# Reordered value loads, first-product copies, slot loads and x mixing in an attention and two-layer kernel

### Which function is being tuned?

```python
# q, k, v: (4, 8, 576, 64) f32; x after attention: 2304 tokens x 512
scores = scale * np.matmul(q, k.transpose(0, 1, 3, 2))
thresh = np.max(scores, axis=-1, keepdims=True) - tau
scores = np.where(scores >= thresh, scores, -1000000000.0)
attn = np.exp(scores - max); attn = attn / (sum + 1e-09)
x = attn @ v                      # heads joined to (2304, 512)
...
h = x @ w_in;  g = h * tanh(softplus(h));  x = g @ w_out      # layer 1, 512 -> 2048 -> 512
h = x @ w_in2; g = h * clip(h + 3, 0, 6) / 6; out = g @ w_out2  # layer 2
```

### What was edited?

Four orders are changed; no instruction's size is.

1. SyncE, attention: the load of an iteration's first pair of values stands right behind the first head load, ahead of the store of the mixed output weights and ahead of the second head load; the store is split in two, for the high and the low part.
2. ScalarE, up phase: the copy of a quad's first product (`keep_first`) stands ahead of the rounding of the next quad's weights.
3. SyncE, last quad of a round: the loads of the down phase's slots 0 to 5 stand ahead of the stores of mixed weights; the load of raw input weights goes one quad later, and the high part's store and the next output weights' load stand behind slot 12 when they fall in the last quad.
4. VectorE and ScalarE, down phase: the four mixes of the next round's x move from slots 6 to 9 to slots 25 to 30, their roundings from slots 12 to 36 to mostly 27 to 38, their low parts from slots 25 to 51 to slots 40 to 54 with the seventh in the next round's first quad. The x products are rounded in a new order, and `mix_t4` is spread over slots 34 to 44.

```diff
             for it in range(1, ITS):
                 load_head(it, 0)
                 if it > 1:
-                    store_prep_out(0, it - 2)
+                    load_values(it - 1, 0)
+                    store_prep_high(0, it - 2)
+                    store_prep_low(0, it - 2)
                 load_head(it, 1)
                 if it > 1:
                     load_prep_in(0, it - 1)
                     load_prep_out(0, it - 1)
-                    load_values(it - 1, 0)
...
                 for q in range(QUADS):
                     unit, part = divmod(QUADS * r + q, SPANS)
-                    if part == 0 and 1 <= unit < LATE_UNITS + 1:
-                        store_prep_in(*late_unit(unit - 1))
+                    if q == QUADS - 1:
+
+                        for s in range(0, MIXES - 1, 2):
+                            load_slots(r, s)
                     if part == 2 and unit < LATE_UNITS:
-                        store_prep_out(*late_unit(unit))
+                        store_prep_low(*late_unit(unit))
                     if q + 2 < QUADS:
                         load_raw(r, q + 2)
-                    if part == 0 and 1 <= unit < LATE_UNITS:
+                    if part == 0 and 1 <= unit <= LATE_UNITS:
+                        store_prep_in(*late_unit(unit - 1))
+                    if part == 1 and 1 <= unit < LATE_UNITS:
                         load_prep_in(*late_unit(unit))
-                    if part == 2 and unit + 1 < LATE_UNITS:
-                        load_prep_out(*late_unit(unit + 1))
+                    if q < QUADS - 1:
+                        if part == 1 and unit < LATE_UNITS:
+                            store_prep_high(*late_unit(unit))
+                        if part == 2 and unit + 1 < LATE_UNITS:
+                            load_prep_out(*late_unit(unit + 1))
...
-                for s in range(0, SLOTS, 2):
+                for s in range(MIXES - 1, SLOTS, 2):
                     load_slots(r, s)
...
+                    keep_first(r, q)
                     if q + 1 < QUADS:
                         round_w(r, q + 1, 0)
                     else:
                         for s in range(3):
                             round_g(r, s)
-                    keep_first(r, q)
...
-                    if r + 1 < ROUNDS and s % 4 == 0 and 12 <= s <= 36:
-                        round_x(r + 1, (s - 12) // 4)
+                    if r + 1 < ROUNDS and s in ROUND_X_AT:        # 12, 27, 29, 31, 33, 36, 38
+                        round_x(r + 1, X_ORDER[ROUND_X_AT.index(s)])
...
                 for s in range(G_RING, SLOTS):
                     m, j = divmod(s, QUADS)
                     rest_g(r, s)
-                    if nxt and s in (6, 7, 8, 9):
-                        mix_x(r + 1, s - 6)
...
-                    if m == S4_B22:
-                        mix_t4(r, j)
-                    if nxt and s in (25, 27, 33, 35, 39, 49, 51):
-                        rest_x(r + 1, (25, 27, 33, 35, 39, 49, 51).index(s))
+                    if s in MIX_T4_AT:                            # 34, 35, 36, 38, 39, 41, 43, 44
+                        mix_t4(r, MIX_T4_AT.index(s))
+                    if more and s in MIX_X_AT:                    # 25, 26, 28, 30
+                        mix_x(r + 1, MIX_X_AT.index(s))
+                    if more and s in REST_X_AT:                   # 40, 45, 48, 49, 51, 54
+                        rest_x(r + 1, X_ORDER[REST_X_AT.index(s)])
```

More of the change, by code:

```diff
@@ L298, in g_slot @@
             return t[:, s % G_RING, :]
[L301 to L308, removed]
         def group(r, q):
@@ L318, in attention_and_layers @@
         CHAIN_OF = (0, 1, 2, 3, 0, 1, 3)
+        X_ORDER = (A11_B11, S1_T1, S3_T3, S2_T2, A22_T4, A12_B21, S4_B22)
+        X_MIXES = X_ORDER[1:5]
         UP_ORDER = (A11_B11, S2_T2, S1_T1, S3_T3, A12_B21, S4_B22, A22_T4)
@@ L396, in store_prep_in, with store_prep_high, store_prep_low @@
                 sp.dma_start(w_in_mix[layer][u, :, :], prep_in[:, :, :].rearrange("p m n -> p (m n)")).then_inc(prep_in_stored, 16)
-            def store_prep_out(layer, u):
+            def store_prep_high(layer, u):
+                sp.wait_ge(prep_out_rounded, QUADS * layer + u + 1)
+                dst = w_out_mix[layer][:, u, :, :].rearrange("m p (h n) -> p m h n", h=2)
+                sp.dma_start(dst[:, :, 0, :], f32(prep_high[:, :, :])).then_inc(prep_out_stored, 16)
+            def store_prep_low(layer, u):
                 sp.wait_ge(prep_out_split, QUADS * layer + u + 1)
                 dst = w_out_mix[layer][:, u, :, :].rearrange("m p (h n) -> p m h n", h=2)
-                sp.dma_start(dst[:, :, 0, :], f32(prep_high[:, :, :])).then_inc(prep_out_stored, 16)
                 sp.dma_start(dst[:, :, 1, :], f32(prep_low[:, :, :])).then_inc(prep_out_stored, 16)
@@ L408, in load_raw @@
                 sp.wait_ge(prep_in_stored, 16 * (QUADS * layer_of(r) + q + 1))
-                after(sp, w_low_by_pool, lows_by_pool(quad - 1))
-                after(sp, w_low_by_dve, lows_by_dve(quad - 1))
+                after(sp, w_low_ready, MIXES * (quad - 1))
                 sp.dma_start(raw[q % 2][:, :, :].rearrange("p m n -> p (m n)"), w_in_mix[layer_of(r)][q, :, :]).then_inc(raw_loaded[q % 2], 16)
@@ L442, in _ @@
                     load_values(it - 1, 1)
-            store_prep_out(0, ITS - 2)
+            load_values(ITS - 1, 0)
+            store_prep_high(0, ITS - 2)
+            store_prep_low(0, ITS - 2)
             load_prep_in(0, ITS - 1)
             load_prep_out(0, ITS - 1)
-            for b in range(PAIRS_IT):
-                load_values(ITS - 1, b)
+            load_values(ITS - 1, 1)
             load_raw(0, 0)
@@ L472, in store_block @@
                     sp.dma_start(rows, y_block(r, b).rearrange("p (t d) -> p t d", d=DW)).then_inc(stored, 16)
-                for s in range(0, SLOTS, 2):
+                for s in range(MIXES - 1, SLOTS, 2):
                     load_slots(r, s)
+                    if s == RING - 2:
+                        if part == 1 and unit < LATE_UNITS:
+                            store_prep_high(*late_unit(unit))
+                        if part == 2 and unit + 1 < LATE_UNITS:
+                            load_prep_out(*late_unit(unit + 1))
                     if r + 1 < ROUNDS and s in (6, 10):
@@ L606, in up @@
                 quad, slot = QUADS * r + q, slots_before(r) + MIXES * q + m
[L607 to L610, removed]
+                pe.wait_ge(w_low_ready, MIXES * quad + m + 1)
                 if q == 0:
-                    pe.wait_ge(x_low_ready, MIXES * r + m + 1)
+                    pe.wait_ge(x_low_ready, MIXES * r + X_ORDER.index(m) + 1)
                 if m == 0 and q >= 2:
@@ L771, in round_x @@
             def round_x(r, m):
-                mixes = (S3_T3, S2_T2, A22_T4, S1_T1)
-                if m in mixes:
-                    act.wait_ge(x_mixed, 4 * r + mixes.index(m) + 1)
+                if m in X_MIXES:
+                    act.wait_ge(x_mixed, 4 * r + X_MIXES.index(m) + 1)
                 elif 0 < r < SPANS:
@@ L858, in _ @@
                     if it == ITS - 2 and s in (8, 10, 12, 16):
-                        round_x(0, (8, 10, 12, 16).index(s))
+                        round_x(0, X_ORDER[(8, 10, 12, 16).index(s)])
                     if it == ITS - 1 and s in (4, 6, 8):
-                        round_x(0, 4 + (4, 6, 8).index(s))
+                        round_x(0, X_ORDER[4 + (4, 6, 8).index(s)])
                     if it == ITS - 1 and s == 16:
@@ L880, in _ @@
             gate(0, 0, B12)
+            ROUND_X_AT = (12, 27, 29, 31, 33, 36, 38)
             for r in range(ROUNDS):
@@ L998, in mix_x @@
                 after(dve, x_mixed, 4 * r + n)
-                m, a, b, op = ((S3_T3, x_block(r, B22), x_block(r, B12), ALU.subtract),
+                m, a, b, op = ((S1_T1, x_block(r, B12), x_block(r, B11), ALU.subtract),
+                               (S3_T3, x_block(r, B22), x_block(r, B12), ALU.subtract),
                                (S2_T2, x_mix[:, S3_T3, :, :], x_block(r, B11), ALU.add),
-                               (A22_T4, x_block(r, B21), x_mix[:, S2_T2, :, :], ALU.subtract),
-                               (S1_T1, x_block(r, B12), x_block(r, B11), ALU.subtract))[n]
+                               (A22_T4, x_block(r, B21), x_mix[:, S2_T2, :, :], ALU.subtract))[n]
                 nc.vector.tensor_tensor(x_mix[:, m, :, :], a, b, op).then_inc(x_mixed, 1)
             def rest_x(r, m):
-                dve.wait_ge(x_high_ready, MIXES * r + m + 1)
+                dve.wait_ge(x_high_ready, MIXES * r + X_ORDER.index(m) + 1)
                 dve.wait_ge(x_mixed, 4 * r + 4)
@@ L1011, in rest_x @@
                 nc.vector.tensor_tensor(x_low[:, m, :, :], src, f32(x_high[:, m, :, :]), ALU.subtract).then_inc(x_low_ready, 1)
[L1013 to L1018, removed]
             def add_u(r, q):
@@ L1140, in _ @@
             scale_mixed(PAIRS - 1, 1)
```

(38 more changed lines are left out.)

8 lines of the change are left out of this document (3 added, 5 removed).

### What does the profiler show before the change?

The page is one execution under the profiler, slowest core; times in us unless marked ns, Lnnn a source line. Parts: engine busy times, 40 slices in busy tenths (PEclk is TensorE's granted clock), DMA queues, the critical chain, the costliest instruction groups (busy, mean ns, idle before and its releaser), DMA issues.

```text
span 1114.8 us, 19752 instructions
## 1 busy us (share of the span) xinstructions
PE 1044.8 (94%) x6856; PEld 928.9 (83%) x6856; DVE 855.3 (77%) x1684; ACT 664.5 (60%) x1225; POOL 538.0 (48%) x555
## 2 busy tenths in 40 slices
PE   6989889889998999999799997998999999999998
PEld 5666666666665889999799987997999999999998
DVE  7868667777783779958796777968798688957885
ACT  5858667778785457555465554654565556545543
POOL 7795686878983560067203760056401770057300
PEclk9989899999999999999999998999999999999999
DMA  6264562653652669757894779835675438733574
GB/s 187 87 212 124 152 201 76 204 166 122 186 165 90 207 221 373 265 187 236 284 339 142 237 241 344 281 135 198 219 254 198 142 117 289 258 128 132 181 246 159
DMA packets 135730, 222.54 MB, mean 200 GB/s; under 512 B 9168, under 2 KB 76240, under 8 KB 135632
## 3 DMA queue, kind: packets, MB, share of 16 engines
q1 hardware_dynamic: 135632, 221.29, 59.2%
HBM read 172.49 MB, written 48.76 MB: 198 GB/s over the span
## 4 chain that ended last, share of the span: by engine, by line
PE 61%; DMA 7%; POOL 7%; ACT 6%; DVE 6%; issue 5%; SPq 5%; DVEq 0%; ACTq 0%; POOLq 0%
PE banks L631 7%; PE banks L633 6%; PE banks L632 6%; PE banks L672 5%; PE banks L674 5%; PE banks L673 5%; PE banks L666 5%; PE banks L667 5%; PE banks L668 5%; PE banks L566 4%; DMA raw<-w_in_mix 3%; PE banks L513 3%; POOL prep_low L1267 3%; POOL ring L1291 2%; DMA values<-v 2%
## 5 line engine op out<-in xcount | busy, mean ns | idle before, releaser
L1291 POOL TENSOR_TENSOR ring<-raw,ring 128x256 fp32r<-128x256 f32 x336 | 274.9, 854 | 431.5 <-ACT ring L799 431.5
L631 PE MATMUL banks<-x_high,ring 128*128 128x384 f32 x672 | 229.1, 341 | 21.6 <-ACT first_kept L811 10.1
L633 PE MATMUL banks<-x_high,ring 128*128 128x384 f32 x672 | 225.5, 336 | 0.0
L632 PE MATMUL banks<-x_low,ring 128*128 128x384 f32 x672 | 225.3, 335 | 0.0
L970 DVE TENSOR_REDUCE neg_max<-banks 128x1 f32<-128x576 f32 x144 | 108.2, 751 | 77.2 <-PE banks L513 76.7
L631 PEld LDWEIGHTS banks<-x_high,ring 128*128 128x128 f32 x672 | 126.3, 188 | 36.4 <-issue 27.6
L666 PE MATMUL banks<-ring,g_high 128*128 128x256 f32 x504 | 143.0, 284 | 1.1 <-DVE g_low L1089 1.1
L667 PE MATMUL banks<-ring,g_high 128*128 128x256 f32 x504 | 142.8, 283 | 0.0
L668 PE MATMUL banks<-ring,g_low 128*128 128x256 f32 x504 | 142.8, 283 | 0.0
L633 PEld LDWEIGHTS banks<-x_high,ring 128*128 128x128 f32 x672 | 126.5, 188 | 0.0
L632 PEld LDWEIGHTS banks<-x_low,ring 128*128 128x128 f32 x672 | 126.4, 188 | 0.0
(11 more groups left out here) (99 smaller groups left out, 2233.5 us busy)
## 6 DMA issues: line engine op xcount, KB each, us to landing
ring<-w_out_mix SPq DMA_DIRECT2D x168, 512.0 KB, 4.4
raw<-w_in_mix SPq DMA_DIRECT2D x48, 896.0 KB, 6.4
w_in_mix<-prep_in SPq DMA_DIRECT2D x16, 896.0 KB, 4.4
w_out_mix<-prep_high SPq DMA_DIRECT2D x16, 896.0 KB, 4.3
w_out_mix<-prep_low SPq DMA_DIRECT2D x16, 896.0 KB, 7.2
q_raw<-qT SPq DMA_DIRECT2D x64, 144.0 KB, 3.0
k_raw<-kT SPq DMA_DIRECT2D x64, 144.0 KB, 2.9
prep_in<-w_in SPq DMA_DIRECT2D x64, 128.0 KB, 3.0
```

The costliest lines, as they stand in the source:

```text
L631: nc.tensor.matmul(dst, w[:, 0, cols], high, start=(t == 0 and m < 4), stop=False, skip_group_check=True)
L632: nc.tensor.matmul(dst, w[:, 0, cols], low, start=False, stop=False, skip_group_check=True)
L633: mm = nc.tensor.matmul(dst, w[:, 1, cols], high, start=False, stop=(t == KH - 1), skip_group_check=True)
L1291: nc.gpsimd.tensor_tensor(ring_slot(slot)[:, 1, :], raw[q % 2][:, m, :], f32(ring_slot(slot)[:, 0, :]), ALU.subtract).then_inc(w_low_by_po ...
```

### How long did it take before?

| | before |
|---|---|
| time, median of 3 | 1115.96 us |
| profiled execution: time / span | 1116.65 us / 1114.8 us |
| TensorE busy | 1044.8 us (94%) |
| VectorE busy | 855.3 us (77%) |
| ScalarE busy | 664.5 us (60%) |
| GpSimd busy | 538.0 us (48%) |
| 16 DMA engines, HBM traffic | 59.2% of the span, 198 GB/s |
| mean granted TensorE clock | 0.985 |

### Faster or slower?

Faster: a run takes 4.2% less time than it did.

The changed kernel took 1069.85 us, the median of 4 runs (1066.08 to 1073.17), beside 1116.14 us for the kernel before; the ratio is 0.9583, with a 95% interval of 0.9539 to 0.9627. Measured again beside other runs of the kernel before, it took 1068.76 us (ratio 0.9560, 0.9531 to 0.9589).

The account below looks back on a forecast made before the run. The prediction took TensorE, busy 94% of the span, to bound the kernel, so only its idle time could be won. It summed 13 + 9 + 7 - 5 = 24 us, giving 1116 - 24 = 1092 us, range 1083 to 1102.

Parts of the forecast that it names:

- the values: Attention: values' load issued about 10 us earlier removes TensorE's waits; 13 of 16.6 us counted, the threshold loop taking some back.
- the slot loads: Round ends: six slots requested ahead of stores and mixed-weight loads; 9 us counted of 10.8 us in 2 waits.
- the copy: Up phase: first product's copy ahead of the weight rounding; 7 us counted of 10.1 us in 13 waits.
- -5 for VectorE: Down phase: four x mixes moved into a half holding x's low parts, about 3.5 us more there; 5 us charged.
- First failed step: Whole sum: gains taken as TensorE's idle time in waits, with no term for the granted clock.
- The other side: Down phases: VectorE falls behind in each second half, 6 us a round, 30 us in five; about 1117 or 1120 us; slower 0.03.

### Why was the prediction too low in its gain?

The forecast was 13 us for the values, 9 for the slot loads, 7 for the copy and -5 for VectorE, 24 us in all. The kernel got 46 us faster because TensorE stood idle for 32 us less and did the rest of its work faster: in the profiled pair its busy time fell by 18 us with the same 6856 matmuls, 14 of them because TensorE's granted clock stood at half (1.2 instead of 2.4 GHz) for 5.4 us instead of 34.2. Two steps of the sum failed, of about equal size: it put the clock at nothing, and it charged 5 us for VectorE's edit, which gained.

**First failed step: a wait of TensorE was counted once, and it can cost twice.** The sum took idle times from the profile and nothing for the clock. But the granted clock fell to 1.2 GHz inside the longer waits and stayed there after them. Before, half clock stood in three of the attention's iterations, which took 44.4 us, beside 41.4 for the next one without; in the changed kernel the same three took 38.7 us. That is 3 x 3.0 = 9 us in the attention, and about 3.5 us where two down phases begin. With eight added products in place of the wait and the load as late as before, the clock stayed at 1.00 in those iterations. How much the clock cost differs from execution to execution: by the mean granted clock of 11 executions before (0.985) and 9 of the changed kernel (0.995), and 0.9 us for each 0.001, it is some 9 us of the 46, an estimate, and 14 us in the profiled pair, where the changed kernel's execution was its fastest. The profile's line of the granted clock showed it before the change, with an 8 in two slices of the attention and one in the rounds, and I passed over it. The Trainium skill, "TensorE: Matmul & The Clock Gate", section "HAM oscillation — how this bites in real kernels", describes such a case: TensorE's wait for a DMA lets the clock fall, and the matmuls after it start slow. The trace agrees, with 0.50 granted from 73.8 us on, in a wait that ended at 74.8 us; but not every such wait did it here.

**Second failed step: VectorE's edit, forecast a loss of 5 us, measured a gain of 7.5 us.** With the edit (the late mixes of x and all that goes with them) undone, the changed kernel took 1077.31 us. This is the step whose sign was wrong, and 12 us of the error. I judged the down phase by VectorE's mean load, 60.4 of 70 us, in a window that held all of it and 9 us of the next up phase, and did not ask where in it the load had been. And I had not noticed that the diff also moves VectorE's first three low parts of g behind the adds of the last quad. With those alone put back the changed kernel took 1074.97 us, 5.1 us more (the intervals overlap), and TensorE waited 9.7 us in 6 for VectorE's second add instead of 1.0. That leaves 2.3 us, within the noise, for the late mixes and the rest of the edit: they cost nothing, where 5 us were charged. In the kernel before, moving the low parts with the mixes left early gained nothing (about 1.4 us off each up phase of layer 2, about as much onto its first two down phases).

**Values, forecast 13 us, measured 16.5 (undone in the changed kernel, 1086.32 us) to 18 (alone in the kernel before, 1099.69 us).** The mechanism was right: the load no longer stood behind GpSimd's low part and eight other DMA issues, and was issued some 14 us earlier in its iteration, where 10 were forecast. Of 16.6 us of waits 13.4 came back, as forecast, since the wait for ScalarE's `probsT` grew by 3.2 us (in the iterations of 41.1 and 41.3 us, where ScalarE waited for GpSimd). The clock made up the rest.

**Slot loads, forecast 9 us, measured 17 (alone, 1100.13 us) to 18 (undone, 1087.73 us).** The term was sized by the slot waits alone (10.8 to 3.1 us with this edit alone, 7.7 us). The same reordering brought the raw input weights earlier: ScalarE's 4.8 us of waits for them vanished, and 5.4 us of TensorE's waits for the first product's copy went too. The clock after the two slot waits is the rest, some 4 us.

**Copy ahead of the rounding, forecast 7 us, measured 6.4 when put back (1076.23 us) and 2.5 when applied alone, a gain that its interval does not tell from none.** The size was right in the changed kernel, in part by luck. Alone, 5.7 us of waits for ScalarE became 6 us for VectorE's add (5.7 to 10.1 us) and for GpSimd. With VectorE's three low parts moved as well those for the add went too, but the slot waits grew from 10.8 to 17.4 us and the two gained 4.2 us together. So what the copy pays depends on the low parts and on when the slots come, and neither stood in the sum; no run tells the two needs apart. The slot reordering had by itself taken half of the copy's own wait.

**The sum.** Putting the four parts back singly cost 16.5, 18, 6.4 and 7.5 us, together 48 us, against 46 us for the whole: the parts explain it with little left over. Against my 13, 9, 7 and -5 the differences are about 4, 9, -1 and 12 us. With the values or the slots put back the mean granted clock was 0.989 instead of 0.995, some 5 us of each by the estimate above; with the copy or VectorE's edit put back it was 0.996. What stays open is the 13 us of the VectorE edit alone, of which the rounds show 3, and how often a given wait brings the half clock: seven kernels with late values had 0 to 4 such stretches in the attention iterations with waits.

**The other side.** I gave 0.03 to a slower kernel, through a VectorE that falls behind late in the down phase. There was no wait for VectorE's low parts of g at all afterwards, so that way did not open.

### What carries over to other kernels?

Read the granted clock beside the waits: a wait after which the clock is at half costs its own length and about half of the slow stretch that follows it, and removing it pays both. When work moves from one stretch to another, look at how full the one it leaves is, not only the one it enters; and before pricing two reorderings that touch one wait, ask which engine releases it next, since one alone may only change the name of the wait. A load can be late because of the queue that issues it: eight DMA issues of 0.4 to 0.6 us stood ahead of a load for which TensorE waited 3 us. And time won ahead of a wait for something else is lost in that wait: two edits that shortened the up phases gained little until the slots came earlier.

### What did the runs show of the hardware that was not expected?

A wait of 2.3 us was followed by half clock, and not in every execution. TensorE waited 2.3 us for ScalarE between 228 and 243 us in both profiles of the changed kernel; the first had no half clock there, the second had it from 236.8 us on (same columns as the stretches above):

```profile
230.00:236.80 6.80, 4.65 (x33) 2.74 (x32) 3.58 (x9) 4.02 (x7) 6.33 (x9) 1.00 0.48 175
236.90:240.10 3.20, 3.17 (x12) 1.93 (x12) 1.62 (x4) 1.80 (x4) 2.96 (x4) 0.50 0.06 10
```

One program has several times mostly for this reason: executions of the kernel before went from 1112.6 us at a mean granted clock of 0.989 to 1126.3 us at 0.977, about 0.9 us for each 0.001 over 19 of them. And work added in a wait was free: 8 further matmuls in each of seven iterations left the time where it was (ratio 0.9984).
